# Attention values of two heads in the two halves of the array, with the softmax sums streamed apart

## Chip, core and metric

The kernel runs on one core of one Trainium2 chip. The metric is device time in microseconds (us) of one execution. Engines are named as the profile names them: PE (TensorE, matmuls) and PEld (its weight loads), DVE (VectorE), ACT (ScalarE), POOL (GpSimd), SP (SyncE, which here only issues DMAs).

## What is computed

Three stages in a row, all in float32: an attention with a block mask, a dense layer pair with a softplus between, and a mixture of 8 experts with two chosen for each token. The change touches the first stage and its seam with the second.

```python
B, H, S, D = 4, 8, 576, 64            # 32 heads of 576 tokens, 64 wide
scores = scale * q @ k.T              # per head
scores = where(i // 64 >= j // 64, scores, -1e9)
scores -= max(scores, -1)
attn = exp(scores)
attn = attn / (sum(attn, -1) + 1e-09)
attn_out = attn @ v
...
h = x @ w_in; g = softplus(h); x = g @ w_out      # 2304 tokens, 512 -> 2048 -> 512
...
# experts: router with noise, top 2 of 8, relu(x @ w1[e]) @ w2[e], weighted sum
```

## The kernel before

Every engine has its own hand-written program, and semaphores join them; the order of the work is exactly the order of the loops. 32 heads are worked off in rounds `r`. In round `r` PE computes the row scores of head r+2 (`score`, lines 1255 and 1256: five items of 128 queries, each as a high-part and a low-part matmul in fp32r), the transposed scores of head r+1 (`column_scores`, lines 1277 and 1278: three groups), and the values of head r (`weigh`, line 1290). DVE takes the row maxima of head r+2 (`row_max`, lines 857 and 860), splits them in two parts (`columns`, lines 867 and 869), PE turns them (`transpose_max`, line 1261), and DVE writes them into two of the rows of `q_two` (`shift`, line 874), from where the column scores of the next round subtract them. ACT turns the column scores to probabilities (`exp`, lines 626 and 630) and rounds the next heads' q and k (lines 614, 617, 620); POOL makes their low parts (`low_parts`, lines 502 and 507) and splits the weights of the second stage chunk by chunk (`split_chunk`, lines 520 and 522).

`weigh` uses full float32. Its stationary operand is 128 columns wide: 64 columns of v and 64 columns of ones, side by side in `v_sb`. So one stream of the probabilities gives the 64 value rows of the head in one half of the partitions of `o_ps` and, in the other half, 64 copies of the softmax sum. A head has eight such matmuls: five for the second 288 queries (288, 288, 288, 192 and 64 columns) ahead of `transpose_max`, three for the first 288 (288, 160, 32) behind it. The profile shows each as two records, here called passes, since float32 is multiplied in two.

`take_den` (ACT, lines 636 and 638) makes the reciprocal of the sum from `o_ps` by a logarithm and an exponential, and `norm` (DVE, line 882) multiplies it with the values into `xT`. PE waits for `norm` of head r-1 ahead of `weigh(r)`, since both use `o_ps` (banks 6 and 7). The probabilities have two buffers.

After the last round PE goes into `group(0)` of the second stage: `up` (lines 1335 to 1337), with `down` (lines 1351 to 1353) from the third step on. `up` needs `x_hi` and `x_lo` of the first 384 tokens (ACT line 664, DVE line 892), and `down` needs the weights that POOL splits with `split_chunk(1, c)`.

Of the kernel before, what the change touches and what calls it, by code (L numbers as in the profile page):

```python
# [31 lines left out]
SLOTS = 4  # L32
QW = QT * P
# [73 lines left out]
def build(nc, qT, kT, v, w_all, w_gate, w_noise, noise, out, x_sorted, y_packed, gate_of):  # L107
    ctx = ExitStack()
    with ctx:
# [27 lines left out]
        with ExitStack() as tmp:  # L137
            sb("hold", [P, 2 * WCOLS], FP32, tmp)
            k_one = sb("k_one", [P, SLOTS, QW], FP32R, tmp)
            k_two = sb("k_two", [P, SLOTS, QW], FP32R, tmp)  # L140
            v_sb = sb("v_sb", [P, SLOTS, QT, VW], FP32, tmp)
            neg_max = sb("neg_max", [P, 2, QT], FP32, tmp)
            max_cols = sb("max_cols", [P, 2, K_COL], FP32, tmp)
# [41 lines left out]
        with ExitStack() as tmp:  # L185
            xs = sb("xs", [P, DM], FP32, tmp)
            xs_hi = sb("xs_hi", [P, DM], FP32R, tmp)
            xs_lo = sb("xs_lo", [P, DM], FP32R, tmp)
        x2 = sb("x2", [P, GT, XW], FP32)
# [25 lines left out]
        h_sb = sb("h_sb", [P, EFF], FP32)  # L215
        hT_hi = sb("hT_hi", [P, EFF], FP32R)
        den = h_sb[:, 0:SEQ].rearrange("p (a n) -> p a n", a=2)
# [15 lines left out]
        maxT_ps = ps7[:, 512 - P:512]  # L233
# [26 lines left out]
        s_inv = sem("s_inv")  # L260
        s_v_ones = sem("s_v_ones")
# [73 lines left out]
        def rest(h):  # L335
            return own(h + 1)
# [20 lines left out]
        def _(sp):  # L357
# [7 lines left out]
            def load_v(h, s):  # L365
                sp.dma_start(v_sb[:, s, 0:4, own(s)],
                             v[h:h + 1, 0:4 * P, :].rearrange("a (t p) d -> p (a t) d", p=P)).then_inc(s_v[s], 16)
                sp.dma_start(v_sb[0:SEQ - 4 * P, s, 4, own(s)],
# [13 lines left out]
            for h in range(HEADS):  # L382
                if h >= SLOTS - 1:
                    wait(sp, s_o, h - 3)
                    load_v(h, h % SLOTS)
# [13 lines left out]
                if h % 4 == 1 and h >= 5:  # L399
                    load_pair(0, h // 4)  # L400
# [60 lines left out]
        def _(pool):  # L461
# [84 lines left out]
            for c in range(CPW):  # L546
                if c == 0:
                    pool.wait_ge(s_colT, 3 * HEADS)
                if c == 10:
                    pool.wait_ge(s_xT_sb, HEADS)  # L550
# [56 lines left out]
        def _(act):  # L607
# [14 lines left out]
            def exp(h, g):  # L622
                act.wait_ge(s_colT, 3 * h + g + 1)
                if g == 0:
                    wait(act, s_o, h - 1)
                    act.activation(probsT[:, h % 2, 0:SEQ].rearrange("p (a n) -> p a n", a=2), colT_ps[0], ACT.Exp,
                                   scale=0.125).then_inc(s_exp, 1)
                else:
                    at = SEQ + 512 * (g - 1)
                    act.activation(probsT[:, h % 2, at:at + 512], colT_ps[g], ACT.Exp, scale=0.125).then_inc(s_exp, 1)  # L630
# [15 lines left out]
            for r in range(-1, HEADS + 1):  # L646
# [4 lines left out]
                if r >= 1:  # L651
                    take_den(r - 1)
                if 0 <= r + 1 < HEADS:
                    for g in range(3):
                        exp(r + 1, g)
# [4 lines left out]
                if r == HEADS - 4:  # L660
                    act.wait_ge(s_xT_sb, 2 * KD)
                if HEADS - 4 <= r < HEADS:
                    k = r - (HEADS - 4)
                    act.activation(x_hi[:, k, :], xT[:, k, 0:GN], ACT.Copy).then_inc(s_x_hi, 1)

# [74 lines left out]
            def group(g, routes):  # L740
# [3 lines left out]
                for f in range(FC):  # L744
                    softplus(g, f)
                    if routes and f == 5:
# [16 lines left out]
            act.wait_ge(s_xT_sb, HEADS)  # L763
# [70 lines left out]
        def _(dve):  # L834
# [43 lines left out]
            def norm(h):  # L878

                dve.wait_ge(s_inv, h + 1)  # L880
                at = h // HPB * SEQ
                dve.tensor_tensor(xT[own(h), h % HPB // 2, at:at + SEQ].rearrange("p (a n) -> p a n", a=2),  # L882
                                  o_ps[own(h), :, :], den[own(h), :, :], ALU.mult).then_inc(s_xT_sb, 1)

            for n in range(2):
                dve.memset(v_sb[:, n::2, :, rest(n)], 1.0).then_inc(s_v_ones, 1)
                dve.memset(v_sb[SEQ - 4 * P:P, n::2, 4, own(n)], 0.0).then_inc(s_v_ones, 1)
# [7 lines left out]
            for r in range(-2, HEADS + 1):  # L895
                for n in range(QT):
                    if r + 2 < HEADS:
                        row_max(r + 2, n)
                    if n == 1 and r >= 1:
                        norm(r - 1)  # L900
# [3 lines left out]
                if HEADS - 3 <= r:  # L904
                    split_first(r - (HEADS - 3))
# [165 lines left out]
            def group(g, routes):  # L1071
                if routes:
                    split_x(g)
                for f in range(FC):
                    softplus(g, f)
                    if g is LAST and f == 0:
# [24 lines left out]
            dve.wait_ge(s_xT_sb, HEADS)  # L1101
# [134 lines left out]
        def _(pe):  # L1236
# [44 lines left out]
            def weigh_ready(h):  # L1281

                pe.wait_ge(s_v[h % SLOTS], 32 * (h // SLOTS + 1))
                pe.wait_ge(s_exp, 3 * h + 3)

            def weigh(h, a, t):

                q0, end = max(t * P, a * HALF), a * HALF + HALF
                at = PT_AT[t] + q0 - t * P
# [262 lines left out]
```

## Time and profile before

| | us |
|---|---|
| median of 3 runs | 1199.84 (1199.53 to 1201.46) |
| the profiled execution, its own time | 1198.86 |
| its span, first to last instruction | 1197.1 |
| PE busy | 1158.4 (97%) |
| PE weight loads busy | 1048.0 (88%) |
| DVE, ACT, POOL busy | 483.1, 471.8, 493.3 (39% to 41%) |
| granted TensorE clock, mean | 0.99 |

A page of the profile gives the busy time of each engine, then the span in 40 slices, then the costliest groups of instructions. A timeline gives instructions in order of time with start and length. Matmuls overlap in the records: the distance from one start to the next is what a matmul costs, and its own length is longer. Attention takes the first 238 us of the span, the dense layers follow, then the experts.

### The profile page before, as it was taken

Reading aid. Unit: us, or ns where it says so; the run is one execution under the profiler, and the core shown is the slowest. Engines: PE = TensorE matmul, PEld = TensorE weight load, DVE = VectorE, ACT = ScalarE, POOL = GpSimd, SP = SyncE. Lnnn points to the kernel's source line nnn. Section 1 sums busy time; section 2 is a strip of 40 time slices with the busy share of each in tenths; the row PEclk is TensorE's granted clock in tenths of the full one; section 3 lists DMA queues with packets and bytes.
Section 4 is the critical chain, followed back from the end, with each engine's and each line's share of the span. In section 5 each row is a group of like instructions: output and inputs, shape, how many; then the busy total and the mean of one; then the engine's idle time right before and its main releaser. Section 6 shows DMA issues by size and latency. Waiting matters only on the chain. (4 is left out here: it accounts for less than half of the span.)

```text
span 1197.1 us, 20763 instructions
## 1 busy us (share of the span) xinstructions
PE 1158.4 (97%) x6347; PEld 1048.0 (88%) x6348; DVE 483.1 (40%) x1073; ACT 471.8 (39%) x861; POOL 493.3 (41%) x494
## 2 busy tenths in 40 slices
PE   5999999899999999999999989999999999999995
PEld 4899999799999999999999877888888888888884
DVE  6666666453454453544457353111111111111630
ACT  4777777543434344343433322222223222222221
POOL 6555555480010020200146358900544799803722
PEclk9999999999999999999999999999999999999998
DMA  5655544300000010100113274211514555113974
GB/s 143 187 171 166 162 140 123 120 28 1 1 36 18 0 53 0 53 0 8 46 71 115 97 252 148 71 44 44 182 47 175 170 198 184 44 44 115 343 210 71
DMA packets 84660, 122.09 MB, mean 102 GB/s; under 512 B 33408, under 2 KB 33408, under 8 KB 84608
## 3 DMA queue, kind: packets, MB, share of 16 engines
q1 hardware_dynamic: 65344, 78.35, 20.7%
q0 software_dynamic: 7168, 21.05, 5.8%
q10 hardware_dynamic: 12096, 22.03, 5.5%
q8 instruction: 28, 0.46, 0.2%
q14 instruction: 24, 0.20, 0.0%
HBM read 87.68 MB, written 33.72 MB: 101 GB/s over the span
## 5 line engine op out<-in xcount | busy, mean ns | idle before, releaser
L522 POOL TENSOR_TENSOR W<-raw,W 128x512 fp32r<-128x512 f32 x160 | 208.3, 1302 | 13.3
L520 POOL TENSOR_SCALAR W<-raw 128x512 fp32r<-128x512 f32 x160 | 101.4, 634 | 187.2 <-DMA raw<-w_all 185.8
L1031 DVE TENSOR_TENSOR hT_lo<-ps,hT_hi 128x512 fp32r<-128x512 f32 x82 | 52.8, 686 | 270.7 <-ACT hT_hi L730 270.7
L542 POOL DMA_INDIRECT x_sorted<-x,rows_of x30 | 30.3, 1011 | 288.4 <-DVE rows_of L982 277.0
L676 ACT ACTIVATE h_abs<-ps 128x384 f32<-128x384 f32 x96 | 47.3, 493 | 235.9 <-PE ps L1337 225.6
L1335 PE MATMUL ps<-x_hi,W 128*128 128x384 f32 x384 | 131.5, 342 | 2.7 <-DVE g_sb L917 1.4
L1422 PE MATMUL ps<-W,xs_hi 128*128 (+1 forms) x320 | 130.5, 408 | 2.9 <-DVE xs_lo L1025 2.7
L917 DVE SCALAR_TENSOR_TENSOR g_sb<-ps,h_abs 128x384 f32<-128x384 f32 x96 | 53.5, 558 | 196.4 <-ACT h_abs L680 195.1
L1448 PE MATMUL ps<-W,hT_hi 128*128 (+1 forms) x328 | 129.2, 394 | 2.1 <-DVE hT_lo L1031 2.1
L1449 PE MATMUL ps<-W,hT_hi 128*128 (+1 forms) x328 | 128.6, 392 | 0.0
L1337 PE MATMUL ps<-x_hi,W 128*128 128x384 f32 x384 | 128.5, 335 | 0.0
L1336 PE MATMUL ps<-x_lo,W 128*128 128x384 f32 x384 | 128.4, 334 | 0.0
L1450 PE MATMUL ps<-W,hT_lo 128*128 (+1 forms) x328 | 128.4, 391 | 0.0
L1353 PE MATMUL ps<-g_hi,W 128*128 128x384 f32 x384 | 128.3, 334 | 0.0
L1351 PE MATMUL ps<-g_hi,W 128*128 128x384 f32 x384 | 128.3, 334 | 0.0
L1352 PE MATMUL ps<-g_lo,W 128*128 128x384 f32 x384 | 128.3, 334 | 0.0
L1424 PE MATMUL ps<-W,xs_lo 128*128 (+1 forms) x320 | 126.7, 396 | 0.0
L1423 PE MATMUL ps<-W,xs_hi 128*128 (+1 forms) x320 | 125.8, 393 | 0.0
L1290 PE MATMUL ps<-probsT,v_sb 128*128 128x288 f32 (+4 forms) x512 | 103.2, 349 | 2.4 <-DVE xT L882 2.4
L1290 PEld LDWEIGHTS ps<-probsT,v_sb 128*128 128x128 f32 x512 | 87.5, 193 | 16.5 <-issue 2.5
L730 ACT ACTIVATE hT_hi<-ps 128x512 fp32r<-128x512 f32 x82 | 44.7, 595 | 103.1 <-PE ps L1432 102.0
L736 ACT ACTIVATE y_sb<-ps 128x512 f32<-128x512 f32 x33 | 19.8, 600 | 154.2 <-PE ps L1450 143.1
(228 smaller groups left out, 2329.8 us busy)
## 6 DMA issues: line engine op xcount, KB each, us to landing
raw<-w_all SPq DMA_DIRECT2D x80, 512.0 KB, 6.9
xs<-x_sorted ACTq DMA_DIRECT2D x40, 256.0 KB, 2.7
y_packed<-y_sb ACTq DMA_DIRECT2D x40, 256.0 KB, 2.0
q_raw<-qT SPq DMA_DIRECT2D x64, 144.0 KB, 2.9
k_raw<-kT SPq DMA_DIRECT2D x64, 144.0 KB, 3.0
out<-y_high SPq DMA_DIRECT2D x18, 256.0 KB, 5.9
y_packed<-zeros SPq DMA_DIRECT2D x17, 256.0 KB, 3.1
v_sb<-v SPq DMA_DIRECT2D x32, 128.0 KB, 2.2
```

The source lines that it names most:

```text
L522: pool.tensor_tensor(W[:, buf, 1, at], raw[buf][c // 2][:, c % 2, :], hi.bitcast(FP32), ALU.subtract).then_inc(s_w, 1)
L1290: return mm(o_ps[:, a, q0 - a * HALF:HALF], v_sb[:, h % SLOTS, t, :], probsT[:, h % 2, at:at + end - q0], start=t == 0, stop=t == (2, QT - ...
L1335: mm(h_ps[f % 2], w_hi, x_hi[:, k, :], start=k == 0, stop=False)
L1336: mm(h_ps[f % 2], w_hi, x_lo[:, k, :], start=False, stop=False)
L1337: last = mm(h_ps[f % 2], w_lo, x_hi[:, k, :], start=False, stop=k == KD - 1)
L1351: mm(acc[d], w_hi, g_h, start=f == 0, stop=False)
L1352: mm(acc[d], w_hi, g_l, start=False, stop=False)
L1353: last = mm(acc[d], w_lo, g_h, start=False, stop=f == FC - 1)
L1422: mm(o, x_h, w_hi, start=k == 0, stop=False)
L1448: mm(ey_ps[:, :], h_h, w_hi, start=f == 0, stop=False)
L1449: mm(ey_ps[:, :], h_h, w_lo, start=False, stop=False)
L1450: last = mm(ey_ps[:, :], h_l, w_hi, start=False, stop=f == EF - 1)
```

## The change

The values of two heads are now computed together, at the end of odd rounds: `weigh_ready(j)` and `weigh` run for heads 2j and 2j+1 in turn, with a stationary operand of 64 columns of v, and write to partitions 0 to 63 and 64 to 127 of `o_ps`. The ones have left `v_sb`. A new function `total(j)` runs in the next even round, at its end and ahead of `transpose_max`: it streams the probabilities of both heads against 64 columns of ones into the same `o_ps`, after ACT has copied the values to `o_sb` (`take_values`). Before that POOL adds the second key tile of the probabilities onto the first in place (`fold`, 128x448, one for each head), so `total` skips tile 1. `take_den` and `norm` work on two heads at once on 128 partitions. The probabilities have four buffers; `transpose_max` writes to bank 4 in place of bank 7; the wait of PE for `norm` becomes a wait for the logarithm. The last `total`, `take_den` and `norm` are moved into the first steps of the second stage. POOL's chunk splits move from odd to even heads, and its two `fold`s stand ahead of `low_parts` of the odd heads from 5 on.

```diff
-            v_sb = sb("v_sb", [P, SLOTS, QT, VW], FP32, tmp)
+            v_sb = sb("v_sb", [P, SLOTS, QT, DH], FP32, tmp)
+            probs_d = sb("probs_d", [P, PT_W], FP32, tmp)
...
+        ones_v, ones_short = (h_sb[:, SEQ + n * DH:SEQ + (n + 1) * DH] for n in range(2))
...
-        maxT_ps = ps7[:, 512 - P:512]
+        maxT_ps = ps4[:, 512 - P:512]
...
+        def probs(h):
+            return (probsT[:, 0, :], probsT[:, 1, :], probs_c[:, :], probs_d[:, :])[h % PROBS]
+        def pairs_done(h):
+            return h // 2 + 1
...
-            for h in range(HEADS):
-                if h >= SLOTS - 1:
-                    wait(sp, s_o, h - 3)
-                    load_v(h, h % SLOTS)
+            for h in range(HEADS + 2):
+                if h - 2 >= SLOTS - 1:
+                    wait(sp, s_o, pairs_done(h - 2 - SLOTS))
+                    load_v(h - 2, (h - 2) % SLOTS)
...
+            def fold(h):
+                p = probs(h)
+                pool.wait_ge(s_o, pairs_done(h))
+                pool.tensor_tensor(p[:, P:SEQ], p[:, P:SEQ], p[:, PT_AT[1]:PT_AT[1] + SEQ - P], ALU.add)\
+                    .then_inc(s_fold, 1)
             for h in range(2, HEADS):
+                if h >= 5 and h % 2 == 1:
+                    fold(h - 5)
+                    fold(h - 4)
                 low_parts(h)
-                if h % 2 == 1:
-                    split_chunk(0, h // 2 - 1)
-            split_chunk(0, CPW - 1)
+                if h >= 4 and h % 2 == 0:
+                    split_chunk(0, h // 2 - 2)
+            for h in range(HEADS - 4, HEADS):
+                if h % 2 == 0:
+                    split_chunk(0, CPW - (HEADS - h) // 2)
+                fold(h)
...
-            def take_den(h):
-                act.wait_ge(s_o, h + 1)
-                act.wait_ge(s_shift, min(h + 3, HEADS))
-                wait(act, s_xT_sb, h)
-                act.activation(den[own(h), :, :], o_ps[rest(h), :, :], ACT.Ln, bias=tiny[rest(h), :]).then_inc(s_den, 1)
-                act.wait_ge(s_den, h + 1)
-                act.activation(den[own(h), :, :], den[own(h), :, :], ACT.Exp, scale=-1.0).then_inc(s_inv, 1)
+            def take_values(j):
+                act.wait_ge(s_o, j + 1)
+                wait(act, s_xT_sb, j)
+                act.activation(o_sb[:, :, :], o_ps, ACT.Copy).then_inc(s_o_sb, 1)
+            def take_den(j):
+                act.wait_ge(s_total, j + 1)
+                wait(act, s_xT_sb, j)
+                act.activation(den, o_ps, ACT.Ln, bias=tiny[:, :]).then_inc(s_den, 1)
+                act.wait_ge(s_den, j + 1)
+                act.activation(den, den, ACT.Exp, scale=-1.0).then_inc(s_inv, 1)
...
-                if r >= 1:
-                    take_den(r - 1)
+                if r >= 2:
+                    if r % 2 == 0:
+                        take_values((r - 2) // 2)
+                    else:
+                        take_den((r - 3) // 2)
...
+            def weigh(h, a, t):
+                o, p = stream(h, a, t)
+                return mm(o, v_sb[:, h % SLOTS, t, :], p, start=t == 0, stop=t == (2, QT - 1)[a])
+            def total(j):
+                pe.wait_ge(s_o_sb, j + 1)
+                pe.wait_ge(s_fold, 2 * j + 2)
+                for a in range(2):
+                    tiles = ((0, 2), (0, 2, 3, 4))[a]
+                    for t in tiles:
+                        for h in (2 * j, 2 * j + 1):
+                            o, p = stream(h, a, t)
+                            last = mm(o, ones_short if t == QT - 1 else ones_v, p, start=t == 0, stop=t == tiles[-1])
+                last.then_inc(s_total, 1)
...
-                wait(pe, s_xT_sb, min(r, HEADS))
+                if r % 2 == 0 and r >= 2:
+                    total((r - 2) // 2)
                 if c:
+                    weigh_ready(r // 2)
                     for t in range(QT):
-                        weigh(r, 1, t)
+                        for h in (r - 1, r):
+                            weigh(h, 1, t)
                 if a:
                     transpose_max(r + 2)
                 if c:
                     for t in range(3):
-                        last = weigh(r, 0, t)
+                        for h in (r - 1, r):
+                            last = weigh(h, 0, t)
                     last.then_inc(s_o, 1)
...
+                    if not routes and f == 1:
+                        total(PAIRS - 1)
```

In the changed kernel `c` is true in odd rounds alone, and `weigh_ready(j)` also waits for the logarithm of the pair before (`s_den`). The places below show how the instructions stood and now stand.

PE before, from the last scores of a round to the first of the next; line 1290 is `weigh`, 1261 `transpose_max`:

```order
L1256 MATMUL ps<-k_two,q_two 128x128
L1290 MATMUL ps<-probsT,v_sb 128x288 x3
L1290 MATMUL ps<-probsT,v_sb 128x192
L1290 MATMUL ps<-probsT,v_sb 128x64
L1261 MATMUL ps<-ident,max_cols 106x128
L1290 MATMUL ps<-probsT,v_sb 128x288
L1290 MATMUL ps<-probsT,v_sb 128x160
L1290 MATMUL ps<-probsT,v_sb 128x32
L1255 MATMUL ps<-k_one,q_one 128x288
```

PE in the changed kernel, the same place of an odd round; line 1340 is `weigh`, 1303 `transpose_max`, 1297 and 1298 `score`:

```order
L1298 MATMUL ps<-k_two,q_two 128x128
L1340 MATMUL ps<-probsT,v_sb 64x288 x6
L1340 MATMUL ps<-probsT,v_sb 64x192 x2
L1340 MATMUL ps<-probsT,v_sb 64x64 x2
L1303 MATMUL ps<-ident,max_cols 106x128
L1340 MATMUL ps<-probsT,v_sb 64x288 x2
L1340 MATMUL ps<-probsT,v_sb 64x160 x2
L1340 MATMUL ps<-probsT,v_sb 64x32 x2
L1297 MATMUL ps<-k_one,q_one 128x288
```

And in an even round, where line 1351 is `total` and `h_sb` holds the ones:

```order
L1298 MATMUL ps<-k_two,q_two 128x128
L1351 MATMUL ps<-probsT,h_sb 64x288 x2
L1351 MATMUL ps<-probsT,h_sb 64x32 x2
L1351 MATMUL ps<-probsT,h_sb 64x288 x4
L1351 MATMUL ps<-probsT,h_sb 64x192 x2
L1351 MATMUL ps<-probsT,h_sb 64x64 x2
L1303 MATMUL ps<-ident,max_cols 106x128
L1297 MATMUL ps<-k_one,q_one 128x288
```

A stretch of 64-column matmuls now stands between 128-column ones three times for each two rounds (twice in the odd round, once in the even one), and behind `transpose_max` of an even round the next scores follow at once.

POOL in the changed kernel, one period of two heads; line 547 is `fold`, 517 and 522 `low_parts`, 535 and 537 `split_chunk`:

```order
L547 TENSOR_TENSOR probsT<-probsT 128x448 x2
L517 TENSOR_TENSOR k_two<-k_raw,k_one 64x576
L522 TENSOR_TENSOR q_one<-q_raw,q_one 64x576
L517 TENSOR_TENSOR k_two<-k_raw,k_one 64x576
L522 TENSOR_TENSOR q_one<-q_raw,q_one 64x576
L535 TENSOR_SCALAR W<-raw_1 128x512
L537 TENSOR_TENSOR W<-raw_1,W 128x512
```

Before, the same period has no `fold`. The two `fold`s wait for the values of their pair, so the four `low_parts` instructions behind them now start after the end of an odd round.

## Rows read from the trace of the kernel before

**Rows 1.** Stretches: length, busy us (count) of PE, PEld, DVE, ACT, POOL; clock, DMA share, GB/s.
```profile
100.00:200.00 100.00, 100.00 (x617) 90.87 (x616) 65.77 (x136) 75.56 (x121) 55.69 (x45) 1.00 0.51 144
232.00:239.00 7.00, 5.20 (x19) 4.27 (x20) 1.22 (x2) 1.59 (x4) 5.92 (x6) 0.76 0.98 361
```

**Rows 2.** Timeline of PE, one round: start us, length us, engine, line, operands, count.
```profile
125.29 0.38 PE L1255 MATMUL ps<-k_one,q_one 128*128 128x288 f32 x1
125.51 0.30 PE L1256 MATMUL ps<-k_two,q_two 69*128 69x288 f32 x1
...
126.93 0.43 PE L1255 MATMUL ps<-k_one,q_one 128*128 128x384 f32 x1
...
128.96 2.16 PE L1290 MATMUL ps<-probsT,v_sb 128*128 128x288 f32 x10
130.96 0.27 PE L1261 MATMUL ps<-ident,max_cols 128*106 128x128 f32 x1
131.06 1.06 PE L1290 MATMUL ps<-probsT,v_sb 128*128 128x288 f32 x6
131.96 0.38 PE L1255 MATMUL ps<-k_one,q_one 128*128 128x288 f32 x1
```

**Rows 3.** Timeline of PE in short windows: starts of single passes of line 1290.
```profile
123.07 0.65 PE L1290 MATMUL ps<-probsT,v_sb 128*128 128x288 f32 x2
...
123.79 0.49 PE L1290 MATMUL ps<-probsT,v_sb 128*128 128x192 f32 x2
```

**Rows 4.** Timeline of PE in the dense layers: fp32r matmuls of 384 columns.
```profile
299.82 0.33 PE L1337 MATMUL ps<-x_hi,W 128*128 128x384 f32 x1
299.99 0.33 PE L1335 MATMUL ps<-x_hi,W 128*128 128x384 f32 x1
```

**Rows 5.** Groups by line and shape, 42 to 218 us: count, busy us, mean ns, idle before.
```profile
L1290 PE MATMUL ps<-probsT,v_sb 128*128 128x288 f32 x216 | 62.7, 413 | 0.0
L502 POOL TENSOR_TENSOR k_two<-k_raw,k_one 64x576 fp32r<-64x576 f32 x26 | 36.4, 1402 | 71.0 <-ACT k_one L614 71.0
L522 POOL TENSOR_TENSOR W<-raw,W 128x512 fp32r<-128x512 f32 x14 | 18.0, 1288 | 1.2
```

**Rows 6.** Timelines of DVE and POOL around the round of rows 2; idle before in brackets.
```profile
124.60 0.83 DVE L874 TENSOR_TENSOR q_two<-ps,own_tile 10x640 fp32r<-10x640 f32 x1 [1.41 <-PE ps L1261]
126.12 0.75 DVE L857 TENSOR_REDUCE neg_max<-ps 64x1 f32<-64x576 f32 x1 [0.69 <-PE ps L1256]
...
129.48 0.17 DVE L867 CAST max_cols<-neg_max 128x5 fp32r<-128x5 f32 x1
...
130.28 1.40 POOL L502 TENSOR_TENSOR k_two<-k_raw,k_one 64x576 fp32r<-64x576 f32 x1 [3.71 <-ACT k_one L614]
```

**Rows 7.** Timelines of DVE and POOL, 28 to 31 us.
```profile
28.68 0.81 DVE L867 CAST max_cols<-neg_max 128x5 fp32r<-128x5 f32 x1
29.52 1.32 DVE L869 TENSOR_TENSOR max_cols<-neg_max,max_cols 128x5 f32<-128x5 f32 x1
...
28.19 1.27 POOL L522 TENSOR_TENSOR W<-raw,W 128x512 fp32r<-128x512 f32 x1
29.42 1.40 POOL L502 TENSOR_TENSOR k_two<-k_raw,k_one 64x576 fp32r<-64x576 f32 x1
```

**Rows 8.** Timeline of PE, the first round with values.
```profile
30.90 0.32 PE L1261 MATMUL ps<-ident,max_cols 128*106 128x128 f32 x1 [0.58 <-DVE max_cols L869]
...
31.95 0.38 PE L1255 MATMUL ps<-k_one,q_one 128*128 128x288 f32 x1
```

**Rows 9.** Timeline of PE, the last rounds and the seam to the dense layers.
```profile
228.29 3.08 PE L1290 MATMUL ps<-probsT,v_sb 128*128 128x288 f32 x16
233.80 4.83 PE L1290 MATMUL ps<-probsT,v_sb 128*128 128x288 f32 x16 [2.42 <-DVE xT L882]
238.46 0.42 PE L1335 MATMUL ps<-x_hi,W 128*128 128x384 f32 x1
...
246.95 0.33 PE L1351 MATMUL ps<-g_hi,W 128*128 128x384 f32 x1
```

More of the change, by code:

```diff
@@ L32 @@
 SLOTS = 4
+PROBS = 4
 QW = QT * P
@@ L188, in build @@
             xs_lo = sb("xs_lo", [P, DM], FP32R, tmp)
+        with ExitStack() as tmp:
+            sb("hold_aux", [P, DM], FP32, tmp)
+            o_sb = sb("o_sb", [P, 2, HALF], FP32, tmp)
+            max_cols = sb("max_cols", [P, 2, K_COL], FP32, tmp)
+            neg_max = sb("neg_max", [P, 2, QT], FP32, tmp)
         x2 = sb("x2", [P, GT, XW], FP32)
@@ L645, in _ @@
                 round_q_again(h)
-            for r in range(-1, HEADS + 1):
+            for r in range(-1, HEADS):
                 if r == -1:
@@ L876, in shift, with norm @@
                                   own_tile[M_MAX:K_COL, :, :], ALU.mult).then_inc(s_shift, 1)
[L878 to L887, printed above, removed]
+            def norm(j):
+                dve.wait_ge(s_inv, j + 1)
+                at = 2 * j // HPB * SEQ
+                dve.tensor_tensor(xT[:, j % KD, at:at + SEQ].rearrange("p (a n) -> p a n", a=2),
+                                  o_sb[:, :, :], den, ALU.mult).then_inc(s_xT_sb, 1)
+            dve.memset(v_sb[SEQ - 4 * P:P, :, 4, :], 0.0).then_inc(s_v_ones, 1)
+            dve.memset(ones_v, 1.0).then_inc(s_v_ones, 1)
+            dve.memset(ones_short[0:SEQ - 4 * P, :], 1.0).then_inc(s_v_ones, 1)
+            dve.memset(ones_short[SEQ - 4 * P:P, :], 0.0).then_inc(s_v_ones, 1)
             dve.wait_ge(s_aux_sb, 4)
@@ L898, in _ @@
                         row_max(r + 2, n)
-                    if n == 1 and r >= 1:
-                        norm(r - 1)
+                    if n == 1 and r % 2 == 1 and r >= 3:
+                        norm((r - 3) // 2)
                 if r + 2 < HEADS:
@@ L1075, in group @@
                     softplus(g, f)
+                    if not routes and f == 1:
+                        norm(PAIRS - 1)
                     if g is LAST and f == 0:
@@ L1279, in column_scores, with weigh_ready, stream @@
                 last.then_inc(s_colT, 1)
[L1281 to L1286, printed above, removed]
+            def weigh_ready(j):
+                wait(pe, s_v_ones, 5 if j == 0 else 0)
+                for h in (2 * j, 2 * j + 1):
+                    pe.wait_ge(s_v[h % SLOTS], 32 * (h // SLOTS + 1))
+                pe.wait_ge(s_exp, 6 * j + 6)
+                wait(pe, s_den, j)
+            def stream(h, a, t):
                 q0, end = max(t * P, a * HALF), a * HALF + HALF
                 at = PT_AT[t] + q0 - t * P
-                return mm(o_ps[:, a, q0 - a * HALF:HALF], v_sb[:, h % SLOTS, t, :], probsT[:, h % 2, at:at + end - q0],
-                          start=t == 0, stop=t == (2, QT - 1)[a])
+                return o_ps[own(h), a, q0 - a * HALF:HALF], probs(h)[:, at:at + end - q0]
+            def weigh(h, a, t):
[7 more added lines that the diff above has]
+                    for t in tiles:
+                        for h in (2 * j, 2 * j + 1):
+                            o, p = stream(h, a, t)
+                            last = mm(o, ones_short if t == QT - 1 else ones_v, p, start=t == 0, stop=t == tiles[-1])
+                last.then_inc(s_total, 1)
             pe.wait_ge(s_const, 13)
@@ L1456, in group @@
                     up(g, f)
+                    if not routes and f == 1:
+                        total(PAIRS - 1)
                     if f >= 2:
```

50 lines of the change are left out of this document (26 added, 24 removed).

## The prediction

> **What bounds the kernel now.** I read the stretches first: in the middle of the attention PE is busy 100 of 100 us at a granted clock of 1.00 (2.4 GHz), while DVE, ACT and POOL reach 66, 76 and 56 [rows 1]. So the attention costs what PE's instruction stream costs, unless the change makes PE wait. The timeline of one round says how that is spent [rows 2]: 125.29 to 131.96 is 6.67 us, of which 3.67 are scores, 2.00 the first part of the values, 0.10 the turn of the maxima (130.96 to 131.06), and 0.90 the second part. So a pair of heads costs 13.34. What follows the attention is bound by PE as well, so a gain or loss in the attention reaches the end.
>
> **What a column costs.** Three passes of 288 columns start within 0.72 us [rows 3], so one costs 0.24 and a column 0.83 ns. An fp32r column costs 0.17 us / 384 = 0.45 ns [rows 4]. A head's values are 1600 columns (1120 and 480) in two passes each: 2 x 1600 x 0.83 ns = 2.67. The two stretches take 2.90, so entering, leaving and narrow matmuls cost 0.23 a head, 0.06 for each of four borders.
>
> **The stream removed and added.** Before, two heads are 3200 columns. Now they are 1600 for the values and 1152 for the sums (tiles 0 and 2: 288 + 32; tiles 0, 2, 3, 4: 288 + 288 + 192 + 64), if the two heads stream side by side. No row shows two matmuls streaming at once, so this has two ends: fully side by side (2.67 + 1.92 = 4.59 us a pair) and one after the other (9.17). I take the first, because two float32 streams ask for two columns in 0.83 ns, no more operand data than the one fp32r stream that reads a column in 0.45 [rows 3, 4]. But the order spoils a part. Each head's matmul is two passes, issued before the other head's two; if passes start in program order, head B's first pass can only start with head A's second. Walking the order at 0.83 ns a column, B trails by one pass of 288: the first stretch of values ends after 1.87 + 0.24 = 2.11, the second after 0.80 + 0.24 = 1.04. In `total` the 32-column pair comes second and is too short to hide a long pass, so it loses the lag twice: 1.92 + 0.24 + 0.2 = 2.4. Sum 5.55, against 5.34 before without borders. **The stream itself saves nothing** in that order; with no lag it would save 0.75 a pair.
>
> The Trainium skill, TensorE: Matmul & The Clock Gate, section "Part 3: Packing small matmuls", has matmuls in distinct column groups run concurrently and measures 2.38x for three; an estimate from that, 1.6x for two, would put the pair's stream at 9.17 / 1.6 = 5.7.
>
> **Borders between 128 and 64 columns.** A pair crosses six (four in the odd round, two in the even one). Before, a border costs 0.06. Whether the array can pass from one shape to the other while matmuls are in flight no row shows, as every matmul before is 128 wide. The ends: nothing extra; or the stream runs dry and starts anew. A 288-column pass is recorded 0.413 long at a pitch of 0.24 [rows 5, 3], so its tail is 0.17. The first matmul behind a wait costs 0.22 to the next start where 288 columns are 0.13 (125.29 to 125.51 [rows 2]; 288 x 0.45 ns), so a start without a preloaded weight is 0.09. The upper end is thus 0.26 a border, the lower 0. I take the tail alone, 0.17, the row nearest to an array that must be empty.
> The Trainium skill, TensorEngine Tiling (Array Packing), section "Tiling Modes", speaks against this change here: "Changing tiling mode (not just tile) drains the TensorE". By that rule the sum keeps a tail at every border, and by a free border it would come out 1.0 a pair lower.
>
> **A cover that is gone.** Behind the turn of the maxima of an even round no values follow. Before, DVE's `shift` starts 0.31 behind the turn (124.29, like 130.96 a round later) and ends at 125.43, 1.14 behind it; PE comes to the next column scores after 0.10 + 0.90 and two score items of 2 x (288 + 288 + 512) fp32r columns, 0.98 + 0.09: 2.1 behind it. Now, without the 0.90, PE comes there 1.2 behind, just in time. But the next row maximum can start only at +1.17 and lasts 0.75, so its bank is free at +1.92, and PE wants it for the third score item at 126.93 - 125.29 + 0.1 = +1.74 [rows 6, 2]. I count 0.2 a pair.
>
> **What lies beside PE.** ACT: two sum logarithms and exponentials on 64 partitions become one copy, one logarithm, one exponential on 128, of the same length per partition; less work. DVE: one `norm` in place of two. POOL: two `fold`s of 448 columns, at 1288 ns for 512 [rows 5] about 1.13 each, so a period has 2 x 1.13 + 4 x 1.41 + 1.9 (a chunk's split) = about 9.9 in some 14 us: it fits. But `fold` waits for the values, so POOL's queue then is fold, fold, low, low: ready at 0.1 + 2.4 + 2.95 = 5.4 behind the end of the odd round, and the scores of that head start when the even round ends, at 6.4: hidden by 1.0. `total` asks for the folds 3.67 into the round, they are done at 2.5. SP: `load_v` is asked for two iterations later, but a v slot is read only at the end of odd rounds, several us behind; nothing.
>
> **Sum of a pair:** 2 x 3.67 scores, 2 x 0.10 turns, 5.55 stream, 6 x 0.17 borders, 0.2 = 14.3, against 13.34: **+1.0 a pair**. Borders at 0 and no stall give 13.1 (-0.25), at 0.26 give 14.85 (+1.5). A pair breaks even near 0.01 with the stall and 0.04 without; the kernel, with what the ends give below, near 0.06.
>
> **The two ends of the attention.** Round 0 had 2.0 of values ahead of the turn, a wait on maxima that POOL had delayed [rows 7, 8], and 0.9 behind. Now it has none, and the chunk split in POOL's way stands later; round 1 starts at about 29.2 in place of 31.95: **-2.7**. Round 29 has pair values where one head's were: 3.15 + 0.68 + 0.1 - 3.0 = **+0.9**. At the seam, before, 228.29 to 246.95 is 18.66 [rows 9]: values 3.0, a wait of 2.42 for `norm` with the clock down to 0.76 of 2.4 GHz over that stretch [rows 1] and values again at 4.7, then `up` three times with waits. Now: total 2.4 + 2 x 0.17, the wait for the logarithm 1.05, values of both 2.67 + 0.24 + 0.3 = 3.2, three `up`s of 12 x 0.173 and a start 6.4, the last total 2.57: 15.96, **-2.7**. It hides behind `up` that POOL's first split now waits for two folds, since `down` asks for it 10 us later.
>
> **Total:** 14 pairs x 1.0 (rounds 1 to 28) - 2.7 + 0.9 - 2.7 = **+9.5** on the profiled 1198.86, 1208.4; the median of the runs stands 1.0 higher, so 1209. This measurement tells about 0.2%, 2.4 us, from no change.
>
> **Rivals.**
> 1. *Borders are nearly free* (0 to 0.06) and the lag partly vanishes. For: the turn of the maxima, a different kind of matmul, costs only 0.10 between float32 passes [rows 2]. Against: it has the same 128-column shape. With 0 to 0.06: a pair at -0.25 to +0.3, sum -9 to -1; without lag 0.95 a pair less, down to -22. So 1177 to 1199, most likely 1194. This is the faster side; it decides from a border below about 0.05. Chance 0.33 (0.26 faster, 0.05 the same, 0.02 slower).
> 2. *DVE is held by POOL.* Where POOL ran tensor_tensor, DVE's small cast and subtraction took 0.81 and 1.32 and ended with POOL's instruction (29.49 and 30.84 against 29.46 and 30.82), where they take 0.17 otherwise [rows 7, 6]. Now the cast comes 4.2 into the even round, during the second `low_parts` instruction (4.0 to 5.4), and the next head's is ready at 5.0 [rows 6], so the subtraction may wait until 6.95 and the turn with it; PE wants the turn at 6.4. About 0.6 a pair on top: +18, 1218. For: the order of `fold`. Against: 0.1 us of luck decides it. Chance 0.16.
> 3. *The halves don't stream together.* 9.17 in place of 5.55 a pair, less the lag: +3.6 and more, x 15 = +55 to +60: about 1262. For: no row shows concurrency. Against: the data rate above. Chance 0.13.
> The forecast has 0.38 (0.37 slower, 0.01 the same).
>
> **Range.** Forecast and second rival reach 1202 to 1225 with borders up to 0.26; the first rival's likely part starts at 1189. 1189 to 1228 leaves out the third and the far end of the first, about 0.18. Faster by over 2.4 us 0.26, within 0.06, slower 0.68.
>
> **What would show it.** The starts of `weigh` and `total` passes: head B's first pass together with head A's second, a 288 pair in 0.48 us (0.96 sinks the forecast, 0.48 without a lagging first pass favours rival 1). The gap from the last 64-column pass to the turn, and back: 0.17 more than 0.05. Rounds: odd 7.3 to 8.0, even 6.4 to 6.6; an even one near 7.1 with `columns` on DVE of over 0.8 is rival 2. PE idle ahead of the last values about 1 us. The forecast is wrong if the pair of rounds is under 13.6 or over 15.

## The result, and the profile after

The changed kernel takes 1192.7 us, the median of four runs (1190.04 to 1193.28), against 1200.04 before: a ratio of 0.9931, 95% interval 0.9915 to 0.9947. That is 0.7% faster. I had forecast 1209, slower, so the sign was wrong. That 1192.7 lies inside the stated range is luck: the range reached down that far for a rival whose condition, nearly free borders, is not met. The first rival's most likely time, 1194, was near, but not altogether for that rival's reasons.

The profiled run took 1193.28 (span 1191.5), 5.6 below the profiled run before. First the stretches of the kernel after: length, busy time and count of PE, PEld, DVE, ACT, POOL, then clock, DMA share, GB/s.

```profile
100.00:200.00 100.00, 99.95 (x797) 80.25 (x795) 68.88 (x126) 68.58 (x113) 75.28 (x60) 1.00 0.58 148
232.00:239.00 7.00, 7.00 (x59) 6.01 (x55) 2.44 (x3) 3.74 (x8) 6.34 (x7) 1.00 0.90 335
```

PE is the bound as before [rows 1]. POOL has gone from 56 to 75 of 100 us (the folds) and still has room. In the seam, 232 to 239, the granted clock is 1.00 in place of 0.76, and PE is busy all of it.

Then PE's timeline around the values of an odd round, after: start, length, line, operands.

```profile
125.47 0.27 PE L1298 MATMUL ps<-k_two,q_two 69*128 69x128 f32 x1
125.67 0.46 PE L1340 MATMUL ps<-probs_c,v_sb 128*64 128x288 f32 x1
125.67 0.46 PE L1340 MATMUL ps<-probs_d,v_sb 128*64 128x288 f32 x1
125.96 0.41 PE L1340 MATMUL ps<-probs_c,v_sb 128*64 128x288 f32 x1
125.97 0.41 PE L1340 MATMUL ps<-probs_d,v_sb 128*64 128x288 f32 x1
...
127.55 0.22 PE L1340 MATMUL ps<-probs_c,v_sb 128*64 128x64 f32 x1
127.56 0.22 PE L1340 MATMUL ps<-probs_d,v_sb 128*64 128x64 f32 x1
127.71 0.32 PE L1303 MATMUL ps<-ident,max_cols 128*106 128x128 f32 x1
127.96 0.46 PE L1340 MATMUL ps<-probs_c,v_sb 128*64 128x288 f32 x1
...
128.80 0.22 PE L1340 MATMUL ps<-probs_c,v_sb 128*64 128x32 f32 x1
...
128.96 0.40 PE L1297 MATMUL ps<-k_one,q_one 128*128 128x288 f32 x1
```

Two things are to be seen. **The heads run exactly beside each other**: probs_c and probs_d start 0.00 to 0.01 apart from their very first pass, and once the first pair is in, the pairs follow 0.24 apart, the time that one head's pass took alone [rows 3]. Nothing trails. **And the borders cost what I had put them at.** From the start of the last score (128 columns of fp32r, worth 0.06) to the first values are 0.20, and the first pair takes 0.29 in place of 0.24: 0.19 for the way in. From the last 64-column pass (0.05) to the turn are 0.16: 0.11 out. From the turn back are 0.25 and then 0.29, where 0.10 stood before [rows 2]: 0.20. From the last 32-column pass (0.03) to the scores are 0.16: 0.13. The mean is 0.16.

The rounds, from one first score to the next (the profile of after has 41.40, 48.75 and 54.76 for three of them): odd ones 7.35, even ones 6.01. From 28.06 to 215.16 are 28 rounds in 187.10, so **a pair takes 13.36, against 13.34 before**. In the middle of the attention the change is worth nothing. All of the gain is in the ends. The rows of PE there, after:

```profile
13.50 0.69 PE L1297 MATMUL ps<-k_one,q_one 128*128 128x384 f32 x1
...
27.96 0.32 PE L1303 MATMUL ps<-ident,max_cols 128*106 128x128 f32 x1 [0.79 <-DVE max_cols L908]
28.06 0.37 PE L1297 MATMUL ps<-k_one,q_one 128*128 128x288 f32 x1
...
215.16 0.38 PE L1297 MATMUL ps<-k_one,q_one 128*128 128x288 f32 x1
...
217.78 0.44 PE L1297 MATMUL ps<-k_one,q_one 128*128 128x384 f32 x1 [0.59 <-DVE neg_max L896]
...
226.29 2.23 PE L1351 MATMUL ps<-probsT,h_sb 128*64 128x288 f32 x24 [0.72 <-POOL probsT L547]
...
229.44 0.43 PE L1340 MATMUL ps<-probs_c,v_sb 128*64 128x288 f32 x1 [0.92 <-ACT h_sb L669]
...
232.34 0.44 PE L1398 MATMUL ps<-x_hi,W 128*128 128x384 f32 x1
...
241.07 0.33 PE L1414 MATMUL ps<-g_hi,W 128*128 128x384 f32 x1
```

Round 1 begins at 28.06, 3.9 earlier than before [rows 8]. Round 29 takes 8.0 where it took 6.7 (+1.3). From there to the first `down` are 17.9 where 21.6 were: -3.7. PE waits 0.72 and 0.92 there, and 0.19 once; before, it waits 0.77, 2.42, 1.26 and 0.29. The clock has a part in it as well. Before, PE has half clock for most of the last head's 16 passes, right behind its wait of 2.42:

```profile
234.00:237.00 3.00, 3.00 (x7) 2.15 (x7) 0.12 (x1) 0.00 (x0) 2.92 (x3) 0.50 1.03 392
```

A granted clock of 0.50 is 1.2 GHz. These passes take 4.66 (233.80 to 238.46) where a head's values take 3.0 otherwise, so 1.7 of the 21.6 is the clock's. The change has more columns to stream in this stretch than before, which takes back part of these gains. With 14 x 0.02 between them that is about -5.9, and 241.07 stands 5.9 ahead of 246.95. The last `up` of the dense layers keeps just that (651.8 against 657.7), so what the attention gains does reach the end.

### The profile page after: what moved, and what is told of

Same layout as the page of the kernel before. It is cut to its first block and busy times, and to the rows that moved or that the text cites. A ratio compares the mean times of both kernels' runs of the same rounds, so it can differ in the third digit from the quotient of the medians.

```text
span 1191.5 us, 21543 instructions
## 1 busy us (share of the span) xinstructions
PE 1152.7 (97%) x6731; PEld 1021.9 (86%) x6732; DVE 490.9 (41%) x1057; ACT 458.8 (39%) x845; POOL 535.1 (45%) x526
## 3 DMA queue, kind: packets, MB, share of 16 engines
q1 hardware_dynamic: 65344, 78.35, 21.2%
## 5 line engine op out<-in xcount | busy, mean ns | idle before, releaser
L537 POOL TENSOR_TENSOR W<-raw,W 128x512 fp32r<-128x512 f32 x160 | 212.9, 1330 | 13.4
L761 ACT ACTIVATE h_sb<-ps 128x512 f32<-128x512 f32 x82 | 49.2, 602 | 78.7 <-PE ps L1487 78.7
L1511 PEld LDWEIGHTS ps<-W,hT_hi 128*128 128x128 f32 x328 | 61.8, 189 | 17.5 <-issue 4.7
```

The source lines that it names most:

```text
L537: pool.tensor_tensor(W[:, buf, 1, at], raw[buf][c // 2][:, c % 2, :], hi.bitcast(FP32), ALU.subtract).then_inc(s_w, 1)
L1511: mm(ey_ps[:, :], h_h, w_hi, start=f == 0, stop=False)
```

## The experiments

I give each variant's median and its ratio to the kernel before from the same chip, and from its trace the length of a pair of rounds, which leaves out what varies from run to run elsewhere.

### When may the second head's pass start?

My sum had passes start in program order. The trace of after says no, but not what holds in its place. Two variants change only the order of issue; the work is the same.

heads_apart, all of one head's matmuls and then all of the other's, in each stretch (`weigh` likewise):

```diff
-                    for t in tiles:
-                        for h in (2 * j, 2 * j + 1):
+                    for h in (2 * j, 2 * j + 1):
+                        for t in tiles:
```

> The change, but with all value matmuls of one head ahead of all of the other (and so in total). Theory A (the record's): a pass starts only after the pass ahead of it in the program; then the halves are used one after the other, two heads' stream costs 9.2 us a pair in place of 4.6, the pair of rounds 17.9 in place of 13.36, and the kernel about 1193 + 16 x 4.6 = 1266 us. Theory B: a pass starts as soon as its own half of the array is free, however many passes of the other half stand ahead; then head B's first pass starts with head A's first, and the time is 1193. Theory C: it looks ahead, but only so far; then a time between, and the lag between the two first passes in the trace tells how far.

two_by_two, two tiles of one head, then two of the other:

```diff
-                    for t in range(QT):
+                    for ts in ((0, 1), (2, 3), (4,)):
                         for h in (r - 1, r):
-                            weigh(h, 1, t)
+                            for t in ts:
+                                weigh(h, 1, t)
```

> The change, but with the matmuls of the heads alternating in twos (two tiles of one, two of the other). Theory A (starts in program order): head B starts with A's fourth pass, 0.72 us late, and each group loses again, about +2.4 us a pair, 1231 us. Theory B or C with a look-ahead of at least four passes: both heads' first passes start together, 1193 us. If the change's own pairs start together only because the two passes of a matmul are issued in alternation, this one shows a lag of one matmul, about 0.5 us a stretch, 1210 us.

heads_apart took 1243.6 (two runs; ratio 1.0359, 1.0321 to 1.0397), a pair 16.4. two_by_two took 1196.0 (0.9947, 0.9930 to 0.9965), a pair 13.48. PE's timeline of heads_apart, where the two heads meet in `total`:

```profile
123.75 1.33 PE L1351 MATMUL ps<-probs_c,h_sb 128*64 128x288 f32 x5
124.75 0.46 PE L1351 MATMUL ps<-probs_d,h_sb 128*64 128x288 f32 x1
124.91 0.33 PE L1351 MATMUL ps<-probs_c,h_sb 128*64 128x192 f32 x1
125.05 0.41 PE L1351 MATMUL ps<-probs_d,h_sb 128*64 128x288 f32 x1
125.07 0.28 PE L1351 MATMUL ps<-probs_c,h_sb 128*64 128x64 f32 x2
```

And of two_by_two, at the start of the values:

```profile
125.71 0.46 PE L1340 MATMUL ps<-probs_c,v_sb 128*64 128x288 f32 x1
125.72 0.46 PE L1340 MATMUL ps<-probs_d,v_sb 128*64 128x288 f32 x1
126.00 0.41 PE L1340 MATMUL ps<-probs_c,v_sb 128*64 128x288 f32 x1
126.01 0.41 PE L1340 MATMUL ps<-probs_d,v_sb 128*64 128x288 f32 x1
```

In heads_apart head d's first pass (124.75) starts while three of head c's are yet to start: the second of 192 columns (124.91) and the two of 64 (from 125.07). A few passes earlier it did not start. In two_by_two the issue order is four passes of c, then four of d, and d's first starts 0.01 behind c's first, ahead of three of c's that were issued before it. Both show the same thing: a pass in the other half of the columns starts ahead of three passes issued before it. In heads_apart more of them stood ahead, and it did not start until only three were left. Strict order is refuted, and so is the thought that the instructions had already been interleaved when the program was made, since heads_apart would then run as fast as after. With the change's own order only one pass has to be overtaken, so the lag is nil.

The Trainium skill, TensorE: Matmul & The Clock Gate, section "Part 3: Packing small matmuls", says that matmuls start and end in program order with no reordering. The starts here differ: 124.75 stands ahead of 125.07. The same section's 2.38x for three column groups led me to an estimate of 1.6x for two; the trace has two passes in 0.24 where one took 0.24, which is 2.0x inside a stretch.

### What does a border cost?

Each variant adds one small bf16 product of 64 streamed columns (unread, into unused columns of bank 6) between the halves of `total`, so inside 64-column work. In extra_full it is 128 columns of the array wide, in extra_half 64 (edit of extra_full):

```diff
+                    if a == 1:
+                        mm(ps6[:, 300:364], ones[:, :], ones[:, 0:64], start=True, stop=True)
```

> The change, with one small bf16 matmul (stationary 128 columns, 64 streamed, into free columns, read by nobody) added between the two parts of each total. It adds two borders between array shapes. Theory 'a border costs 0.17 us': 16 x (0.34 + about 0.05 for itself) = +6.2 us on the change, 1199. Theory 'borders are cheap and the missing gain of a pair is waits': +0.8 to +2 us. In the trace the gap from the last pass ahead of it to the next pass behind it grows by 0.34 more than in extra_half.

> The control of extra_full: the same small matmul with a stationary of 64 columns, so no border is added. Both theories: about 0.05 us each, 16 x 0.05 = +0.8 us on the change, 1193.5.

extra_full took 1196.4 (0.9962, 0.9945 to 0.9979) and extra_half 1192.1 (0.9933, 0.9915 to 0.9951). A pair takes 13.63 and 13.40: the same product costs 0.23 more when it brings two borders with it. PE's timelines of extra_full and of extra_half have it at that place:

```profile
120.70 0.79 PE L1353 MATMUL ps<-probsT,h_sb 128*64 128x288 f32 x8
121.43 0.20 PE L1348 MATMUL ps<-ones 128*128 128x64 bf16 x1
121.56 1.63 PE L1353 MATMUL ps<-probsT,h_sb 128*64 128x288 f32 x16
```
```profile
119.43 0.79 PE L1353 MATMUL ps<-probsT,h_sb 128*64 128x288 f32 x8
120.05 0.20 PE L1348 MATMUL ps<-ones 128*64 128x64 bf16 x1
120.06 1.63 PE L1353 MATMUL ps<-probsT,h_sb 128*64 128x288 f32 x16
```

From the first passes to those behind the product are 0.86 and 0.63. In extra_half the product runs beside a head's pass and is nearly free; in extra_full it has to be streamed alone, at most 0.03 by the 0.45 ns a column of an fp32r product. So a border here costs 0.10 to 0.12. I had expected 0.17. In after the gaps gave 0.11 to 0.20: there the borders lie between float32 and other products, and the first pass inside lasts longer (0.29). The Trainium skill, TensorEngine Tiling (Array Packing), section "Tiling Modes", says that a change of tiling mode drains TensorE. The trace agrees that each change has a price, 0.10 us and more.

### The fold

no_fold leaves POOL's fold out and streams the second tile in `total` (edits: `return` in `fold`, no wait on it, and `tiles = (range(3), range(QT))[a]`).

> POOL folds nothing, and the ones product streams the second key tile too, as two more pairs of passes at the end of every even round: (128 + 256) columns x 2 passes more per pair of heads, 768 column passes at 0.83 ns with the two heads side by side = 0.64 to 0.75 us a pair of heads, x 16 = 10 to 12 us less 0.7 us of the wait for the fold at the seam: about 1203 us, ratio 1.002 to 1.004. By this the fold alone carries the change's gain. Rival: the total hides behind other waits in part, or POOL's fold costs TensorE something (1192 to 1197 us).

It took 1207.35 (1.0037, 1.0023 to 1.0052). An even round has 6.77 where after has 6.00: +0.77, a little above the expectation's 0.75, and 10.8 over 14 pairs. The total is some 4 above the 1203 expected, and three of them lie at the front, outside the fold: its trace stands 2.95 behind that of after by round 1 (31.01 against 28.06). PE's fp32r products there cost 0.83 ns a column until 29.6, in after until 21.2, against 0.45 later. Its two fastest runs, 1202.4 and 1202.8, are still above the kernel before (1200.5). So the division of labour is what decides: **without the fold this change would be a small loss.**

### The two causes of waiting in the changed kernel, taken away

turn_half writes the turn of the maxima as a product of 64 columns, in the half that holds the maxima's rows (from round 1 on), and puts it between the halves of `total` in even rounds, so that values follow it again:

```diff
+                mm(maxT_ps[DH:K_COL, 0:P], max_cols[:, h % 2, DH:K_COL], ident[:, :], start=True, stop=True)\
...
-                    total((r - 2) // 2)
+                    total((r - 2) // 2, (1,) if a else (0, 1))
...
-                    transpose_max(r + 2)
+                    (turn_max if r >= 1 else transpose_max)(r + 2)
+                if a and r % 2 == 0 and r >= 2:
+                    total((r - 2) // 2, (0,))
```

> From round 1 on, the turn of a row's maxima is a 64-column product like its neighbours, and in even rounds it stands between the two halves of the total. Were a border between a 128-column and a 64-column product worth 0.17 us, as the sum of the prediction has it (0.12 to 0.14 by the pair of runs with an extra matmul), an odd round loses two borders (-0.25 to -0.34) and its wait for the shift (0.24), and pays for a two-pass product of 128 columns where a transpose stood (0 to +0.24 a pair): about -0.3 us a pair of rounds, 1188 us, ratio to the kernel before 0.989. In even rounds the total then stands on both sides of the turn, so there no border goes. Rival: the turn of an even round comes earlier than the cast of the maxima on VectorE, which POOL's fold holds up until then, and TensorE waits about 0.3 us there in each: no gain, 1192 to 1193 us. If borders cost 0.05 or less, the time doesn't move either (1191 to 1193), but without such a wait in the trace.

fold_later and turn_half_fold_later move one call on POOL (the first alone, the second on top of turn_half):

```diff
+                low_parts(h)
                 if h >= 5 and h % 2 == 1:
                     fold(h - 5)
                     fold(h - 4)
-                low_parts(h)
```

> The same as turn_half, and POOL rounds the next head's low parts ahead of its fold, so the fold falls later, away from VectorE's cast of the maxima. If the wait in even rounds of turn_half is the hold by POOL, it is gone here: 1187 to 1188 us, 4 to 5 us below the changed kernel, and faster than both kernels. If the wait has another cause, this run stands with turn_half. A rival: the fold later makes the total at the end of an even round wait for it, and this run is above turn_half.

> Only POOL's order changes: low parts of the next head ahead of the fold. In the changed kernel VectorE's cast of the maxima is held by POOL (up to 1.12 us where 0.17 is free), but the turn of the maxima isn't waiting for it: no change in time, 1191 to 1194 us, while the cast's mean falls. If the hold by POOL did cost time (the prediction's rival on it), this run would be 2 us or more below the changed kernel.

| kernel | median us | ratio to before, interval | odd round | even round | mean of DVE's cast, ns |
|---|---|---|---|---|---|
| after | 1192.7 | 0.9931, 0.9915 to 0.9947 | 7.37 | 6.00 | 607 |
| fold_later | 1192.3 | 0.9918, 0.9899 to 0.9937 | 7.37 | 6.00 | 213 |
| turn_half | 1189.0 | 0.9894, 0.9872 to 0.9917 | 6.88 | 6.48 | 599 |
| turn_half_fold_later | 1187.4 | 0.9884, 0.9863 to 0.9905 | 6.87 | 6.13 | 218 |

Of turn_half, what PE waited for at the turn (us in total, times, longest), then the timeline of DVE, then that of POOL:

```profile
PE ps L1303 <- DVE max_cols L908: 2.0, 12, 0.2
```
```profile
105.65 1.09 DVE L906 CAST max_cols<-neg_max 128x5 fp32r<-128x5 f32 x1
106.78 0.17 DVE L908 TENSOR_TENSOR max_cols<-neg_max,max_cols 128x5 f32<-128x5 f32 x1
```
```profile
105.30 1.41 POOL L522 TENSOR_TENSOR q_one<-q_raw,q_one 64x576 fp32r<-64x576 f32 x1
```

The same three of turn_half_fold_later:

```profile
PE ps L1303 <- DVE max_cols L908: 0.5, 1, 0.5
```
```profile
104.65 0.17 DVE L906 CAST max_cols<-neg_max 128x5 fp32r<-128x5 f32 x1
```
```profile
102.57 1.15 POOL L547 TENSOR_TENSOR probs_d<-probs_d 128x448 f32<-128x448 f32 x1
105.38 1.41 POOL L517 TENSOR_TENSOR k_two<-k_raw,k_one 64x576 fp32r<-64x576 f32 x1 [1.66 <-ACT k_one L642]
```

In turn_half the odd round loses 0.49: two borders and the wait for the shift. But the turn now wants its maxima earlier in the even round (it stands ahead of the first half of `total`), and the cast that feeds it lasts 1.09 where 0.17 is its free time; it ends when POOL's instruction does (106.74 against 106.71). PE waits in twelve even rounds, 0.2 each beyond the tail of its last pass (from start to start, 106.63 to 107.00, it is 0.37 where 0.05 would do), and the even round grows by 0.48. With POOL's low parts moved ahead, POOL is idle at 104.65, the cast takes 0.17, and the even round gives 0.35 of that back. A pair is then 13.00, 0.37 below after. In fold_later the cast is free as well (607 to 213 ns) and no round changes: **the hold by POOL is real, and costs nothing as long as nobody waits for the cast.** That is how a covered delay looks, and how the same delay looks once the cover is gone. turn_half's pair is as long as after's, so its lower median must come from elsewhere: at the last `up` it is 0.9 ahead of after, and the rest lies behind it, where runs of one kernel differ by as much. turn_half_fold_later is 5.2 ahead there (646.6 against 651.8), which matches its median. It is 1.2% faster than the kernel before, and its slowest run (1188.9) is below every run of the changed kernel (1190.04 and more): the version to keep.

### The ends

Three runs on why the ends gave 5.9 and not the 4.5 of the forecast. last_total_early moves the last pair's `total`, logarithm, reciprocal and `norm` ahead of the first `up`:

```diff
+            total(PAIRS - 1)
...
-                    if not routes and f == 1:
-                        total(PAIRS - 1)
```

> The changed kernel, with the last pair's total, its reciprocal and its norm ahead of the shared expert's up products in place of behind the first of them. TensorE then waits for POOL's folds of heads 30 and 31 (2.4 us and more) with nothing beside it, where the changed kernel issues up products: the first down product 2.4 to 3 us later, 1195 to 1197 us. If the seam's gain of 3.7 us comes mostly from this placement, about that much of it goes; if it comes from elsewhere (the round without values, the clock), the time stays within 1 us.

before_memset_late and before_split_late are the kernel before with one of the change's side effects each: DVE's memsets of v_sb behind the first row maxima, and POOL's chunk splits in even heads.

```diff
-                if h % 2 == 1:
-                    split_chunk(0, h // 2 - 1)
+                if h >= 4 and h % 2 == 0:
+                    split_chunk(0, h // 2 - 2)
```

> The kernel before, with only VectorE's four memsets of v_sb moved behind the first row maxima. In the kernel before the first head's first maximum waits for two memsets of 0.59 us (11.91 and 12.95), and TensorE waits 1.22 us for it (14.62); in the changed kernel they are small and the wait is 0.1. If these memsets are why the change's gain ahead of round 1 is 3.9 us where I forecast 2.7, the first rounds here are 1.1 us earlier in the trace, with 6.67 us a round unchanged: about 1199 us, ratio 0.999. Rival: the value loads, which wait for the memsets, arrive later and head 0's values wait for them (1200 to 1202).

> The kernel before, with POOL's chunk splits one round later, in even heads, as the change has them. In round 0 of before POOL's split runs 27.48 to 29.46 ahead of the next head's low parts. If it delays the turn at 30.90 (wait of 0.58), the third round is 0 to 0.6 us earlier here; the rest as before: 1199 to 1200 us, ratio 0.9990 to 1.0. By the rival this move of the change is worth nothing at either end.

last_total_early took 1198.1 (0.9974, 0.9957 to 0.9990). PE's timeline has the wait as expected:

```profile
235.34 0.43 PE L1349 MATMUL ps<-probs_c,h_sb 128*64 128x288 f32 x1 [2.44 <-POOL probs_d L547]
...
244.55 0.44 PE L1412 MATMUL ps<-g_hi,W 128*128 128x384 f32 x1
```

Its first `down` is 3.5 later than in after, 0.5 of which it already had after the first rounds: 3.0 for the placement. So without `up` to issue while POOL folds, 0.7 of the seam's 3.7 would be left. The lower clock of the seam before does not come back here: the granted clock is 1.00 from 232 to 239 although PE waits 2.44. So its 1.7 is gone in both, and a wait of this length does not bring it by itself; what does, these runs do not show. The median is 5.4 above after, 1.9 more than the trace has at the first `down`; that part lies behind the seam.

before_memset_late took 1201.6 (1.0014, 0.9997 to 1.0032) and before_split_late 1201.3 (1.0004, 0.9988 to 1.0020): no difference from before, and two expectations of a small gain missed. Their traces show the mechanisms, though. These are the rows of PE that matter, first of before:

```profile
14.62 0.69 PE L1255 MATMUL ps<-k_one,q_one 128*128 128x384 f32 x1 [1.22 <-DVE neg_max L857]
...
18.52 0.63 PE L1255 MATMUL ps<-k_one,q_one 128*128 128x512 f32 x1
```

before_memset_late:

```profile
17.39 0.63 PE L1256 MATMUL ps<-k_one,q_one 128*128 128x512 f32 x1
...
20.32 0.69 PE L1256 MATMUL ps<-k_one,q_one 128*128 128x384 f32 x1 [0.91 <-DVE neg_max L857]
...
29.88 0.29 PE L1257 MATMUL ps<-k_two,q_two 69*128 69x256 f32 x1
```

before_split_late:

```profile
18.31 0.46 PE L1262 MATMUL ps<-ident,max_cols 128*106 128x128 f32 x1 [1.94 <-DVE max_cols L870]
...
31.44 0.27 PE L1262 MATMUL ps<-ident,max_cols 128*106 128x128 f32 x1
```

And of before_split_late DVE's row, then POOL's, ahead of 18.31:

```profile
16.99 1.26 DVE L870 TENSOR_TENSOR max_cols<-neg_max,max_cols 128x5 f32<-128x5 f32 x1
```
```profile
16.84 1.39 POOL L502 TENSOR_TENSOR k_two<-k_raw,k_one 64x576 fp32r<-64x576 f32 x1 [2.73 <-ACT k_one L615]
```

With the memsets away the second round's third score item begins at 17.39, as in after (17.40), and 1.13 ahead of before (18.52): this is the part of the front gain that I had not seen. But the moved memsets then stand in the way of the next maximum (0.91), and PE's products stay at 0.83 ns a column until 29.9, in before until 22.3; the second and third round take 8.8 and 9.8 us where they took 6.8 and 7.8. In before_split_late the turn of round 0 waits for nothing (31.44), and the third round is 6.96 where it was 7.76, so the split did delay it; yet a wait of 1.94 at 18.31, 1.1 longer than in before (0.84), has taken the gain ahead of that. It is the hold of DVE by POOL again: the subtraction lasts 1.26 where 0.16 is its free time, and ends at 18.25, with POOL's instruction (18.23). In before that instruction starts 0.19 later, at 17.03, and the subtraction at 17.00 takes 0.16. So 0.2 us in POOL's start decides about 1.1 us of PE's.

## Why the prediction was wrong, step by step

**The step that failed** is in "The stream removed and added": "if passes start in program order, head B's first pass can only start with head A's second". It put the stream of a pair at 5.55 and concluded that "the stream itself saves nothing". The heads start together and the stream is the 4.59 of no lag: 0.95 a pair, 13.3 over 14 pairs. Forecast and median differ by 16.3, so this one assumption carries most of it; the ends, which hold the same lag, give 1.4 more. I had named it as a condition and then put no chance of its own on it; it sat inside the first rival.

**What held.** Fully side by side was right. A border of 0.17: measured 0.16 in the gaps, 0.10 to 0.12 by the added product. The wait of 0.2 in the odd round had the right size, but mostly at another place: I had PE reach the column scores just in time and lose 0.2 at the third score item. The column scores begin at 122.85 where the pitch of the passes has them at 122.69, and the third score item is only 0.08 late at 123.54, 0.24 in all. The 0.09 for a start without a preloaded weight came from a row with no wait ahead of it (125.29), so it wasn't a restart that I read; behind a real wait it is 0.11 (217.78 to the next start at 218.06, 0.28 for 384 columns worth 0.17). It set only the upper end of a border. Odd rounds of 7.35 and even ones of 6.0 (forecast 6.4 to 6.6: the lag counted twice in `total` did not occur). My own sign of error, a pair under 13.6, is met. Put together with what was measured: 7.34 scores, 0.2 turns, 4.59 stream, 0.24 wait and 6 x 0.165 make 13.36.

**Why a pair is worth nothing then.** The stream falls by 0.75 a pair. The borders go from 8 x 0.06 to 6 x 0.165, +0.5, and the wait adds 0.24. It is a draw. The large saving in columns is spent on two costs that lie outside the columns, and turn_half_fold_later gains by taking back half of them.

**The rivals.** The first one's time was near (1194), but by luck in part: half its reason was wrong, as borders are not nearly free; it is the lag that vanishes, wholly. Its sum from -9 to -1 should have read -8 to 0 by its own terms. The second, DVE held by POOL, happens (the cast reaches 1.12 at 119.79, 4.2 into the even round, as forecast) and is covered; fold_later and turn_half tell the two apart. Its 1218 was wrong. The third was refuted by the first pair of passes.

**The ends.** -2.7, +0.9, -2.7 were -3.9, +1.3, -3.7. At the front the 2.7 itself was right (the third round falls from 7.76 to 5.00), but I overlooked the 1.1 of DVE's memsets two rounds earlier. Round 29 has a wait of 0.59 that I had not counted. At the seam the wait for the logarithm was right (1.05 against 0.92); the gain was 1.0 larger than forecast. The sum there held the lag five times (1.1), which did not occur, and the wait of 0.77 for the probabilities, which is gone, was left out, as was the new wait of 0.72 for the fold.

## What to carry to other kernels

When small matmuls are put side by side in the array's column halves, count three things: the columns (they do halve), the changes of shape between wide and half-wide products (0.1 to 0.2 us each here), and what stood behind the removed work as cover. Alternate the matmuls of the two halves one by one or at most two by two; head after head loses two thirds of the overlap (3.1 of 4.6 us a pair). And write the odd wide product between them as a half-wide one if its output fits.

A delay on another engine is to be judged by who waits: the same hold of 0.9 us cost nothing in one order and 0.35 us an even round in the other.

## What the hardware showed that I had not expected

A pass in the other half of the columns starts ahead of three passes issued before it (heads_apart, two_by_two), never seen ahead of more. The half-wide product with the maxima fits beside the other head's pass: in turn_half_fold_later it starts at 105.68, 0.01 behind probs_c's at 105.67. And the time at which PE reaches its full pass rate (0.45 ns a column in place of 0.83) moves a lot between kernels that differ little: 21.2 in after, 22.3 in before, 29.9 in before_memset_late and 29.6 in no_fold. The granted clock in the profile's rows is 1.00 before and behind these points, so it does not tell the two rates apart here. The same product of after and of no_fold:

```profile
21.20 0.28 PE L1298 MATMUL ps<-k_two,q_two 69*128 69x256 f32 x1
```
```profile
21.23 0.41 PE L1296 MATMUL ps<-k_two,q_two 69*128 69x256 f32 x1
```

In before_memset_late a wait of about 0.9 us at 20.3 lies ahead of the late rise. In no_fold there is none: up to 20.9 PE's products start within 0.02 us of those of after, and yet the rise comes 8.4 us later. So neither the edit nor PE's own work accounts for it, and the cause stays open. Up to 3 us of a kernel's time hang on it.
